# A linear-attention kernel: one round more in front of the tensor engine's loop

## The chip, the cores and the metric

The kernel runs on one core of a Trainium2 chip. Five engines work beside each other, each with its own list of instructions: the tensor engine (PE; its weight loads are shown apart as PEld), the vector engine (DVE), the scalar engine (ACT), GpSimd (POOL) and the sync engine (SP), which only starts transfers here. They wait for one another through semaphores. The metric is the device time of one execution in microseconds; before the change it is 1083.21 us, the median of three runs (1082.46 to 1086.68).

## The reference

Three computations follow each other: a recurrent attention with a state per head, a mixture of experts with one expert per token, and a dense layer. The change touches only the first.

```python
B, H, S, D = 4, 8, 768, 40
for t in range(S):
    y[:, :, t] = einsum('bhd,bhde->bhe', rt, state)
    Sa = einsum('bhde,bhe->bhd', state, at)
    state = state * wt[:, :, None, :] - einsum('bhd,bhe->bhde', Sa, bt) + einsum('bhd,bhe->bhde', vt, kt)
# then: expert_idx = argmax(x @ w_gate); out = gate * relu(x @ w1[e]) @ w2[e]
# then: (g @ w_out) with g = max(h, 0) + alpha * min(h, 0), h = x @ w_in
```

## The kernel before

The time axis is cut into chunks of 64 steps, 12 for each half of the batches, so there are 24 steps of work (`STEPS`). Within a chunk the recurrence becomes a set of small matrix products for 16 pairs of heads; between chunks a state of 40 by 40 per head is handed on. A first pass computes for each of the 24 chunks a product g1 and the blocks that have to be inverted. A second pass goes through the chunks again, in order, and carries the state.

On PE a product for all heads is one call of `heads` (L771): 16 matmuls on quarters of the array. The second pass is a loop (`pe.Fori`, L919) of 24 rounds with 17 such products. In the order of the body, by the names of what they produce: w in two parts (alpha_s from `swt`, `alpha` and `ax`; g2_v from `vtm` and `g2`), s, ktm, u, st in two parts, z, m1, sa, sat, a part of y, the rest of st, m2, the g2 product of the next chunk (`with_alpha(second)`, which makes the next round's g2), two further parts of y, and the picks. Between them PE waits, through `arrive`, for DVE and ACT, which move each result from the accumulators (banks BA to BD) to on-chip memory.

Since every round makes the g2 of the round behind it, the first g2 is made ahead of the loop: PE warms up with two large matmuls (`warm`, L842), waits for alpha (`s_alpha0`), computes the first g2 product, warms up with three more, waits for the gate's weights (`s_gw`) and enters the loop. The first round then waits for `ax`, a copy of half of alpha with the partition halves swapped, which two transfers of SP bring (L377), and for the g2 that DVE has masked (L481).

Of the kernel before, what the change touches and what calls it, by code (L numbers as in the profile page):

```python
# [16 lines left out]
BATCH, HEADS, SEQ, DIM = 4, 8, 768, 40  # L17
HALF = PARTS // 2
C = 64
# [16 lines left out]
def rows(i):  # L36
    return slice(HALF * i, HALF * i + HALF)

def live(i):  # L40
    return slice(HALF * i, HALF * i + DIM)
# [57 lines left out]
STEPS = 2 * NCHUNK  # L99
# [5 lines left out]
TR = 3  # L105
# [54 lines left out]
def attention(nc, inp, dram, keep):  # L160

    with ExitStack() as ctx:
        m_ = Memory(nc, ctx)
# [10 lines left out]
        alpha, second = (m_.sb(n, [PARTS, HS, C]) for n in ("alpha", "second"))  # L174
# [5 lines left out]
        btm, ktm, st = (m_.sb(n, [PARTS, HS, DIM]) for n in ("btm", "ktm", "st"))  # L180
        g2, m1, m2, sat, vt = (m_.sb(n, [PARTS, HS, C]) for n in ("g2", "m1", "m2", "sat", "vt"))
        rr = m_.sb("rr", [PARTS, HS + HP, C])
        vtm = m_.sb("vtm", [PARTS, HS + HP, DIM])
        inv = m_.sb("inv", [PARTS, HS, C])
        inv_in = ring("inv_in", 2, [PARTS, HS, B])
        w_tm, sa_tm, swt = (m_.sb(n, [PARTS, HS, DIM]) for n in ("w_tm", "sa_tm", "swt"))
# [8 lines left out]
        def late_part(n, **sizes):  # L195
# [23 lines left out]
        BA, BB, BC, BD = bank  # L219
# [14 lines left out]
        s_blk, s_tt = ([[m_.sem(f"{n}{s}_{part}") for part in range(GROUP)] for s in range(3)] for n in ("s_blk", "s_tt"))  # L234
        s_ax_vtm, s_vt_rr = (m_.sem(n) for n in ("s_ax_vtm", "s_vt_rr"))
        s_step, s_step_dve = m_.sem("s_step"), m_.sem("s_step_dve")
        s_set, s_suf, s_rw, s_wq, s_wc, s_second, s_alpha1, s_alpha0, s_alpha = (m_.sem(n) for n in (
            "s_set", "s_suf", "s_rw", "s_wq", "s_wc", "s_second", "s_alpha1", "s_alpha0", "s_alpha"))
        names = ("turned", "across", "joint", "g1", "bt", "w", "s", "u", "ktm", "z", "m1", "sa", "sat", "st", "g2", "m2", "y", "pick")
        did = {n: m_.sem("pe_" + n) for n in names}  # L240
        out_of = {n: m_.sem("ev_" + n) for n in names}
# [28 lines left out]
        def _(sp):  # L270
            def load_t(j):
                if j >= TR:
                    if j - TR < STEPS:
                        sp.wait_ge(s_alpha1, j - TR + 1)
                    elif j - TR == STEPS:
                        sp.wait_ge(s_alpha0, 1)
                    else:
                        sp.wait_ge(s_alpha, j - TR - STEPS)
                src = inp["wab"][j] if j < STEPS else inp["wak"][j - STEPS]
                sp.dma_start(t_in[j % TR][:, :], src).then_inc(s_t[j % TR], 16)  # L280

# [54 lines left out]
            def load_vt(k):  # L336
                if k >= 1:
                    sp.wait_ge(did["m1"], k)
                sp.dma_start(vt[:, :, :], inp["vt"][k]).then_inc(s_vt_rr, 16)
# [15 lines left out]
            for k in range(STEPS):  # L355
                load_t(k + TR)
                sp.wait_ge(out_of["g1"], k + 2)
                g, n = k // GROUP, k % GROUP
# [13 lines left out]
                if k == STEPS - 2:  # L372
                    load_vtm(0)
                    load_vt(0)
            sp.wait_ge(s_alpha0, 1)
            for h in two:
                sp.dma_start(ax[rows(h)], alpha[rows(1 - h), HP:HS, :]).then_inc(s_ax_vtm, 16)  # L377
            cross_wq(0)
# [26 lines left out]
        def _(dve):  # L405
# [42 lines left out]
            def scaled(j, sem):  # L448
                dve.tensor_tensor(second[:, :, :], in_of(j, 1), suf[j % 2][:, :, 2:WIDE], ALU.mult).then_inc(s_second, 1)
                dve.tensor_tensor(alpha[:, :, :], in_of(j, 0), wq[j % 3][:, :, 0:C], ALU.mult).then_inc(sem, 1)  # L450
# [44 lines left out]
            suffixes(STEPS)  # L495
            prefixes(STEPS)
            dve.wait_ge(did["bt"], STEPS)
            scaled(STEPS, s_alpha0)
            suffixes(STEPS + 1)
            dve.wait_ge(did["g2"], 1)  # L500
            masked(g2, BC).then_inc(out_of["g2"], 1)
# [139 lines left out]
        def _(act):  # L641
# [30 lines left out]
            for k in range(STEPS):  # L672
# [10 lines left out]
                m = k - AT_JOIN  # L683
# [31 lines left out]
                act.copy(off[:, :, B:C], off_all[:, k])  # L715

            def cross_alpha(k):
                act.wait_ge(s_alpha, k)
                act.wait_ge(did["w"], k)
                for h in two:  # L720
                    act.dma_start(ax[rows(h)], alpha[rows(1 - h), HP:HS, :]).then_inc(s_ax_vtm, 16)
# [37 lines left out]
        def _(pe):  # L759
            def arrive(sem, count):  # L760
                pe.wait_ge(sem, count)
                pe.sem_inc(s_settle, 1)

            def eye(h):
                return keep.eye[live(h), HALF * h:HALF * h + DIM]

            def heads(product, out, n, opens=True, closes=True, done=None):
                for i in range(HP):
                    for q, m in COMBOS:
                        row, to, rows_out, lhs, rhs = product(i, q, m)  # L770
                        last = pe.matmul(out[HALF * to:HALF * to + rows_out, row, n * i:n * i + n], lhs, rhs,  # L771
                                         start=opens and i == 0, stop=closes and i == HP - 1)
                if done is not None:
                    last.then_inc(did[done], 1)

            def slot(r, i):
                return HP * r + i

            def turned(src):
                return lambda i, q, m: (q ^ m, m, C, src[live(q ^ m), slot(m, i), :], eye(q ^ m))  # L780

            def with_alpha(src):
                return lambda i, q, m: (q ^ m, q, C, src[live(q ^ m), slot(m, i), :], alpha[live(q ^ m), slot(m, i), :])

            def at_m(t, i, q, m, part):
                return t[part, HS + i if q != m else slot(m, i), :]

            def from_s(rhs):
                return lambda i, q, m: (m, q, DIM, st[live(m), slot(q, i), :], rhs(i, q, m))

            def from_k(rhs):
                return lambda i, q, m: (m, q, DIM, ktm[rows(m), slot(q ^ m, i), :], rhs(i, q, m))

            def from_b(rhs):
                return lambda i, q, m: (m, q, DIM, btm[rows(m), slot(q ^ m, i), :], rhs(i, q, m))
# [33 lines left out]
            def picks():  # L829
                for p in range(QP):  # L830
                    for b in two:
                        for h in HEADS_OF_PAIR:
                            last = pe.matmul(BD[rows(b), h, PICK * p:PICK * p + PICK], yt[live(h), QP * b + p, :], keep.pick[live(h), p, :], start=True, stop=True)
                last.then_inc(did["pick"], 1)
# [5 lines left out]
            def warm(count):  # L840
                for _ in range(count):
                    pe.matmul(BB[:, 0, 0:HS * DIM], keep.ones[:, :], btm_all[:, 0].rearrange("q p e -> q (p e)"), start=True, stop=True)  # L842
# [68 lines left out]
            for n in ("across", "joint"):  # L911
                pe.wait_ge(out_of[n], JOINED + 1)
            pe.wait_ge(out_of["bt"], STEPS + 1)
            warm(2)
            pe.wait_ge(s_alpha0, 1)
            heads(with_alpha(second), BC, C, done="g2")
            warm(3)
            pe.wait_ge(keep.s_gw, 32)
            with pe.Fori(1, STEPS + 1) as i:  # L919
                arrive(s_ax_vtm, 48 * i)  # L920
                arrive(out_of["st"], i)
                heads(alpha_s, BA, DIM, closes=False)
                arrive(out_of["g2"], i)
                heads(g2_v, BA, DIM, opens=False, done="w")
                arrive(out_of["y"], i)
                heads(turned_state, BB, DIM, done="s")
                arrive(out_of["pick"], i)
                heads(turned(second), BD, DIM, done="ktm")
                arrive(out_of["w"], i)
                heads(u_product, BC, DIM, done="u")  # L930
                arrive(out_of["s"], i)
                arrive(out_of["ktm"], i)
                heads(from_s(lambda i, q, m: eye(m)), BD, DIM, closes=False)
                heads(from_k(lambda i, q, m: at_m(vtm, i, q, m, rows(m))), BD, DIM, opens=False, closes=False)
                arrive(out_of["u"], i)
                heads(low_part, BA, DIM, done="z")
                arrive(s_vt_rr, 32 * i)
                heads(m1_product, BB, C, done="m1")
                arrive(out_of["z"], i)
                heads(sa_product, BC, DIM, done="sa")  # L940
                heads(sat_product, BA, C, done="sat")
                arrive(out_of["m1"], i)
                heads(from_s(lambda i, q, m: at_m(rr, i, q, m, live(m))), BB, C, closes=False)
                arrive(out_of["sa"], i)
                heads(from_b(lambda i, q, m: sa_tm[rows(m), slot(q ^ m, i), :]), BD, DIM, opens=False, done="st")
                arrive(out_of["sat"], i)
                heads(m2_product, BA, C, done="m2")
                arrive(s_alpha, i)
                heads(with_alpha(second), BC, C, done="g2")
                heads(from_k(lambda i, q, m: m1[rows(m), slot(q, i), :]), BB, C, opens=False, closes=False)  # L950
                arrive(out_of["st"], i + 1)
                picks()
                arrive(out_of["m2"], i)
                heads(from_b(lambda i, q, m: m2[rows(m), slot(q, i), :]), BB, C, opens=False, done="y")
            pe.wait_ge(s_hot, 1)
            hot = one_hot[:, :, :].rearrange("q e t -> q (e t)")
            pe.matmul(c_bank[:, COUNT], keep.ones[:, :], hot, start=True, stop=True)
# [534 lines left out]
```

## Time and profile before

| | |
|---|---|
| runs, us | 1082.46, 1083.21, 1086.68 |
| profiled execution: span, us | 1081.6 |
| profiled execution: its own time | the page gives the span alone |
| busy: PE, PEld, DVE, ACT, POOL | 90%, 79%, 56%, 29%, 26% |
| mean granted clock of PE | 0.984 |

The span runs from the first to the last instruction of the profiled execution. In the slices, one digit is the busy share of a fortieth of the span (27 us) in tenths; PEclk is the clock that PE was granted, in tenths of the full one. The first pass fills the slices up to 137 us, the second pass the stretch from 145 to 385 us, then come the experts and the dense layer. A timeline row begins with the start in us and the duration of the group, merges equal instructions that follow each other (the number behind the x) and says in brackets how long the engine was idle ahead of it and what ended that. "issue" there means that nothing which the profile shows was waited for. In the profile a MATMUL of the build order counts as two matmuls (PE) and two weight loads (PEld).

### The profile page before, as it was taken

How to read it: one execution, taken by the hardware profiler on the slowest of the kernel's cores; microseconds unless marked ns; L12 is line 12 of the kernel's file. 1: busy time of each engine (PE TensorE's matmuls, PEld its weight loads, DVE VectorE, ACT ScalarE, POOL GpSimd, SP SyncE). 2: the span in 40 equal slices, each digit the busy share in tenths (PEclk: the TensorE clock that was granted, in tenths of full speed). 3: DMA queues.
4: the chain of work that ended last, by engine and by line, in shares of the span. 5: the costliest groups of instructions: out<-in, count | busy, mean ns of one | idle time of the engine just before them, and what ended most of it. 6: DMA issues, size and time to landing. Idle time of an engine off the chain costs nothing. (4 is left out here: it accounts for less than half of the span.)

```text
span 1081.6 us, 47466 instructions
## 1 busy us (share of the span) xinstructions
PE 974.9 (90%) x21177; PEld 853.5 (79%) x21178; DVE 605.9 (56%) x981; ACT 316.1 (29%) x737; POOL 285.7 (26%) x351
## 2 busy tenths in 40 slices
PE   3425879999999998999999999979999999999997
PEld 3425769889888866888878888848999999999997
DVE  8896957898988761111211111146656565655655
ACT  5434645655555500011010010031121222222211
POOL 1008989798910003116611100051101000000000
PEclk9999977999999989999999999999999999999999
DMA  6877656998888537996884544320010101010100
GB/s 230 227 176 213 212 162 196 248 262 254 255 248 260 159 116 252 318 307 216 249 274 160 163 160 162 117 79 25 25 25 25 25 1 25 1 25 2 25 1 25
DMA packets 119984, 159.61 MB, mean 148 GB/s; under 512 B 60164, under 2 KB 91028, under 8 KB 119540
## 3 DMA queue, kind: packets, MB, share of 16 engines
q1 hardware_dynamic: 105636, 125.12, 38.5%
q0 software_dynamic: 5824, 25.28, 7.8%
q10 hardware_dynamic: 8464, 8.43, 2.4%
q8 instruction: 36, 0.59, 0.2%
q14 instruction: 24, 0.20, 0.1%
HBM read 133.15 MB, written 19.23 MB: 141 GB/s over the span
## 5 line engine op out<-in xcount | busy, mean ns | idle before, releaser
L1102 DVE TENSOR_SCALAR ht<-h_bank 128x512 f32<-128x512 f32 x62 | 42.8, 691 | 233.4 <-PE h_bank L1079 233.3
L1365 ACT CAST g_hi<-g 128x512 fp32r<-128x512 f32 x96 | 59.6, 620 | 278.6 <-DVE g L1319 278.6
L1090 PE MATMUL y_bank<-w_all,ht 128*128 x496 | 140.4, 437 | 0.3 <-DVE ht L1102 0.3
L1090 PEld LDWEIGHTS y_bank<-w_all,ht 128*128 128x128 f32 x496 | 92.7, 192 | 35.6 <-issue 1.9
L1234 PE MATMUL y_bank<-w_out_hi,g_hi 128*128 128x320 f32 x380 | 118.0, 311 | 1.4 <-DVE g_lo L1299 1.4
L1079 PE MATMUL h_bank<-xt,w 128*128 128x128 f32 x992 | 119.0, 278 | 0.0
L1234 PE MATMUL y_bank<-w_out_hi,g_lo 128*128 128x320 f32 x380 | 117.5, 309 | 0.0
L1234 PE MATMUL y_bank<-w_out_lo,g_hi 128*128 128x320 f32 x380 | 117.3, 309 | 0.0
L1079 PEld LDWEIGHTS h_bank<-xt,w 128*128 128x128 f32 x992 | 113.1, 192 | 3.8
L1221 PE MATMUL h_bank<-xt_hi,w_in_hi 128*128 128x512 f32 x288 | 113.8, 395 | 0.5 <-DVE xt_hi L1282 0.5
L1221 PE MATMUL h_bank<-xt_hi,w_in_lo 128*128 128x512 f32 x288 | 112.6, 391 | 0.0
L1315 DVE TENSOR_SCALAR neg<-h_bank,slope 128x512 f32<-128x512 f32 x96 | 72.0, 750 | 67.1 <-PE h_bank L1221 66.9
L1299 DVE TENSOR_TENSOR g_lo<-g,g_hi 128x512 fp32r<-128x512 f32 x96 | 66.5, 693 | 65.9 <-ACT g_hi L1365 65.9
L127 POOL TENSOR_TENSOR solved<-solved,share 128x31 f32<-128x31 f32 (+15 forms) x124 | 98.3, 793 | 9.7
L771 PE MATMUL bank<-alpha,second 40*64 40x64 f32 x1568 | 45.4, 271 | 59.0 <-DVE alpha L450 57.5
L124 POOL TENSOR_TENSOR share<-solved,blk 128x31 f32<-128x31 f32 (+15 forms) x124 | 91.2, 736 | 9.7
L771 PEld LDWEIGHTS bank<-alpha,second 40*64 40x64 f32 x1568 | 39.2, 180 | 62.0 <-issue 62.0
L95 POOL DMA_INDIRECT x<-x_rows_mid,order x31 | 30.2, 974 | 178.1 <-DVE order L596 101.4
L1234 PEld LDWEIGHTS y_bank<-w_out_hi,g_hi 128*128 128x128 f32 x380 | 71.4, 188 | 6.4 <-DVE g_lo L1299 2.3
L1221 PE MATMUL h_bank<-xt_lo,w_in_hi 128*128 128x512 f32 x192 | 75.3, 392 | 0.0
L1234 PEld LDWEIGHTS y_bank<-w_out_lo,g_hi 128*128 128x128 f32 x380 | 71.4, 188 | 3.1
L1183 POOL DMA_INDIRECT x<-expert_out_mid,position x24 | 25.4, 1057 | 179.4 <-POOLq L979 91.6
(207 smaller groups left out, 1763.4 us busy)
## 6 DMA issues: line engine op xcount, KB each, us to landing
w<-w_in SPq DMA_DIRECT2D x31, 1024.0 KB, 5.9
t_in<-wab_in SPq DMA_DIRECT2D x24, 776.0 KB, 6.2
t_in<-wak_in SPq DMA_DIRECT2D x24, 776.0 KB, 6.7
w_all<-w_in POOLq DMA_DIRECT2D x8, 1280.0 KB, 8.9
rr<-rr_in SPq DMA_DIRECT2D x24, 384.0 KB, 3.3
w_rest<-w_in SPq DMA_DIRECT2D x62, 128.0 KB, 3.1
vt<-vt_in SPq DMA_DIRECT2D x24, 256.0 KB, 3.9
vtm<-vtm_in SPq DMA_DIRECT2D x24, 240.0 KB, 3.4
```

Source lines behind the costliest of these rows:

```text
L95: pool.indirect_dma_start(out=keep.x[tile % XRING][:, 0:FEAT], out_offset=None, in_=dram["x_rows"], in_offset=bass.IndirectOffsetOnAxis(ap ...
L124: link(eng.tensor_tensor(part, q[:, 0:j + 1, j:j + 1].to_broadcast(shape), h[:, j:j + 1, j + 1:B].to_broadcast(shape), ALU.mult))
L127: link(eng.tensor_tensor(rest, rest, part, ALU.subtract))
L771: last = pe.matmul(out[HALF * to:HALF * to + rows_out, row, n * i:n * i + n], lhs, rhs, start=opens and i == 0, stop=closes and i == HP - 1)
L1079: last = pe.matmul(h_bank[s][h][:, f * ET:(f + 1) * ET], w1[s][:, k, (FH * h + f) * PARTS:(FH * h + f + 1) * PARTS], xt[s][:, k, :], start ...
L1090: last = pe.matmul(y_bank[s][:, 0:FEAT], ht[s][:, f, :], w2[:, ds(e * W2 + f * FEAT, FEAT)], start=f == 0, stop=f == NF - 1)
L1102: dve.tensor_scalar(ht[s][:, FH * n:FH * n + FH, :].rearrange("q f t -> q (f t)"), h_bank[s][n][:, :], 0.0, None, ALU.max).then_inc(s_relu, 1)
L1221: last = pe.matmul(h_bank[j % 2][:, :], w[:, k, f * PARTS:(f + 1) * PARTS], x_part[b % 2][:, k, :], start=n == 0, stop=n == len(passes) - 1)
L1234: last = pe.matmul(y_bank[n][:, 0:FEAT], g_part[j % RING][:, n * PARTS:(n + 1) * PARTS], v[:, f, :], start=f == 0 and p == 0, stop=f == NF ...
L1299: dve.tensor_tensor(g_lo[j % RING][:, :], g[j % 2][:, :], g_hi[j % RING][:, :].bitcast(F32), ALU.subtract).then_inc(s_glo, 1)
L1315: dve.tensor_scalar(neg[j % 2][:, :], h_bank[j % 2][:, :], 0.0, keep.slope[:, f:f + 1], ALU.min, ALU.mult).then_inc(s_neg, 1)
L1365: act.copy(g_hi[j % RING][:, :], g[j % 2][:, :]).then_inc(s_ghi, 1)
```

## The change

The loop has a round 0 in front. The first g2 product is no longer written ahead of the loop: it is the one of round 0. Everything else in the body stands under `pe.If(i > 0)`, in five parts ahead of the g2 product and one behind it, whose Else holds the three warming matmuls and the wait for `s_gw`. The semaphore `s_alpha0` goes; its first count is now count 1 of `s_alpha`, and all waits on `s_alpha` count one higher.

```diff
-            warm(2)
-            pe.wait_ge(s_alpha0, 1)
-            heads(with_alpha(second), BC, C, done="g2")
-            warm(3)
-            pe.wait_ge(keep.s_gw, 32)
-            with pe.Fori(1, STEPS + 1) as i:
-                arrive(s_ax_vtm, 48 * i)
-                arrive(out_of["st"], i)
-                heads(alpha_s, BA, DIM, closes=False)
...
+            warm(5)
+            with pe.Fori(0, STEPS + 1) as i:
+                with pe.If(i > 0):
+                    arrive(s_ax_vtm, 48 * i)
+                    arrive(out_of["st"], i)
+                    heads(alpha_s, BA, DIM, closes=False)
+                    arrive(out_of["g2"], i)
+                    heads(g2_v, BA, DIM, opens=False, done="w")
+                    arrive(out_of["y"], i)
+                    heads(turned_state, BB, DIM, done="s")
+                with pe.If(i > 0):
+                    arrive(out_of["pick"], i)
+                    heads(turned(second), BD, DIM, done="ktm")
...
+                with pe.If(i > 0):
+                    arrive(out_of["sa"], i)
+                    heads(from_b(lambda i, q, m: sa_tm[rows(m), slot(q ^ m, i), :]), BD, DIM, opens=False, done="st")
+                    arrive(out_of["sat"], i)
+                    heads(m2_product, BA, C, done="m2")
+                arrive(s_alpha, i + 1)
                 heads(with_alpha(second), BC, C, done="g2")
...
+                with pe.If(i > 0):
+                    heads(from_k(lambda i, q, m: m1[rows(m), slot(q, i), :]), BB, C, opens=False, closes=False)
+                    arrive(out_of["st"], i + 1)
+                    picks()
+                    arrive(out_of["m2"], i)
+                    heads(from_b(lambda i, q, m: m2[rows(m), slot(q, i), :]), BB, C, opens=False, done="y")
+                with pe.Else():
+                    warm(3)
+                    pe.wait_ge(keep.s_gw, 32)
```

On SP, ACT and DVE only the semaphore changes:

```diff
-                    elif j - TR == STEPS:
-                        sp.wait_ge(s_alpha0, 1)
                     else:
-                        sp.wait_ge(s_alpha, j - TR - STEPS)
+                        sp.wait_ge(s_alpha, j - TR - STEPS + 1)
...
-            scaled(STEPS, s_alpha0)
+            scaled(STEPS, s_alpha)
...
-                act.wait_ge(s_alpha, k)
+                act.wait_ge(s_alpha, k + 1)
```

The order of PE's instructions ahead of the loop and at its head, in the kernel before (the product "alpha,second" is g2's, "btm_all,ones" the warming matmul, "swt,alpha" the first matmul of the body, and ISA one instruction that computes several registers at once):

```order
L771 MATMUL bank<-eye,second 64x40 x16
L842 MATMUL bank<-btm_all,ones 128x320 x2
L771 MATMUL bank<-alpha,second 64x64 x16
L842 MATMUL bank<-btm_all,ones 128x320 x3
L919 UNCONDITIONAL_BRANCH
L919 ISA
```

and in the changed one, at the same place:

```order
L769 MATMUL bank<-eye,second 64x40 x16
L840 MATMUL bank<-btm_all,ones 128x320 x5
L913 UNCONDITIONAL_BRANCH
L914 COMPARE_AND_BRANCH
L759 REGISTER_ALU
```

The g2 product has gone from here, the warming matmuls stand together, and the loop begins with a test in the place of the ISA instruction. The order at the end of the loop in the kernel before:

```order
L771 MATMUL bank<-alpha,second 64x64 x16
L771 MATMUL bank<-m,ktm 40x64 x16
L761 REGISTER_ALU
L833 MATMUL bank<-pick,yt 64x48 x16
L771 MATMUL bank<-m,btm 40x64 x16
L919 REGISTER_ALU
L919 COMPARE_AND_BRANCH
```

and in the changed one:

```order
L759 REGISTER_ALU
L769 MATMUL bank<-alpha,second 64x64 x16
L949 COMPARE_AND_BRANCH
L769 MATMUL bank<-m,ktm 40x64 x16
L831 MATMUL bank<-pick,yt 64x48 x16
L769 MATMUL bank<-m,btm 40x64 x16
L949 UNCONDITIONAL_BRANCH
L840 MATMUL bank<-btm_all,ones 128x320 x3
L955 UNCONDITIONAL_BRANCH
L913 REGISTER_ALU
L913 COMPARE_AND_BRANCH
```

A test stands behind the g2 product, and a jump over the Else ahead of the loop's own register instruction and test. In the middle of the body two products that followed each other now have a branch between them, in the changed kernel:

```order
L769 MATMUL bank<-eye,st 40x40 x16
L922 UNCONDITIONAL_BRANCH
L930 COMPARE_AND_BRANCH
L769 MATMUL bank<-vtm,ktm 40x40 x16
```

The jump there goes to the instruction that comes next; the test falls through in every round but round 0.

## Rows read from the trace of the kernel before

**Rows 1.** The page: span, and the slices of PE and of its granted clock.
```profile
span 1081.6 us, 47466 instructions
...
PE   3425879999999998999999999979999999999997
...
PEclk9999977999999989999999999999999999999999
```
**Rows 2.** Waits of PE: waited for, us in total, times, longest.
```profile
PE bank L771 <- issue: 10.5, 26, 3.1
```
**Rows 3.** Timeline of PE, 126 to 170 us: start, duration, engine, line, operation, count [idle].
```profile
137.82 2.47 PE L842 MATMUL bank<-btm_all,ones 128*128 128x320 f32 x4 [1.60 <-ACT btm_all L682]
140.22 1.13 PE L771 MATMUL bank<-alpha,second 40*64 40x64 f32 x32
141.28 2.75 PE L842 MATMUL bank<-btm_all,ones 128*128 128x320 f32 x6
145.21 0.22 PE L771 MATMUL bank<-swt,alpha 40*64 40x40 f32 x1 [1.18 <-DMA ax<-alpha]
...
145.67 0.68 PE L771 MATMUL bank<-vtm,g 64*64 64x40 f32 x32
...
148.12 0.44 PE L771 MATMUL bank<-vtm,ktm 64*40 64x40 f32 x26
151.62 0.36 PE L771 MATMUL bank<-vtm,ktm 64*40 64x40 f32 x5 [3.06 <-issue]
...
154.66 1.41 PE L771 MATMUL bank<-inv,w_tm 64*40 64x64 f32 x30
...
159.56 0.50 PE L771 MATMUL bank<-alpha,second 40*64 40x64 f32 x9 [0.57 <-issue]
...
162.65 0.31 PE L771 MATMUL bank<-swt,alpha 40*64 40x40 f32 x1
```
**Rows 4.** Windows: length, then busy per engine, granted clock, DMA share, GB/s.
```profile
150.00:152.00 2.00, 0.38 (x9) 0.30 (x12) 0.00 (x0) 0.00 (x0) 1.69 (x5) 0.50 0.21 45
...
172.00:176.00 4.00, 3.71 (x209) 3.58 (x202) 2.84 (x7) 3.60 (x11) 3.61 (x6) 0.78 0.43 126
```
**Rows 5.** Timeline of PE, 168 to 204 us.
```profile
173.58 0.74 PE L771 MATMUL bank<-alpha,second 40*64 40x64 f32 x32
...
175.99 0.22 PE L771 MATMUL bank<-swt,alpha 40*64 40x40 f32 x1 [0.29 <-issue]
...
183.10 0.68 PE L771 MATMUL bank<-alpha,second 40*64 40x64 f32 x32
...
185.44 0.22 PE L771 MATMUL bank<-swt,alpha 40*64 40x40 f32 x1 [0.29 <-issue]
```
**Rows 6.** DMA, PE's instruction queue: 137:146, 148:160, 160:380; packets, MB, share.
```profile
q8 instruction: 1, 0.02, 1.2%
...
q8 instruction: 3, 0.05, 1.7%
...
q8 instruction: 1, 0.02, 0.0%
```
**Rows 7.** Timeline of PE's weight loads, 8 to 155 us.
```profile
88.53 0.56 PEld L854 LDWEIGHTS bank<-share_dve,block_now 32*32 32x32 f32 x44 [0.75 <-issue]
...
92.57 0.45 PEld L854 LDWEIGHTS bank<-w_tm,across_now 32*16 32x16 f32 x45 [2.08 <-issue]
93.28 0.97 PEld L771 LDWEIGHTS bank<-alpha,second 40*64 40x64 f32 x32 [0.26 <-issue]
97.48 0.59 PEld L854 LDWEIGHTS bank<-share_dve,block_now 32*32 32x32 f32 x49 [2.08 <-issue]
102.70 0.50 PEld L854 LDWEIGHTS bank<-ktm,across_now 32*16 32x16 f32 x50 [3.74 <-issue]
103.80 0.98 PEld L771 LDWEIGHTS bank<-alpha,second 40*64 40x64 f32 x32 [0.60 <-issue]
```
**Rows 8.** Timeline of all engines, 200 to 212 us.
```profile
204.30 0.13 PEld L771 LDWEIGHTS bank<-swt,alpha 40*64 40x64 f32 x1 [0.42 <-issue]
```

More of the change, by code:

```diff
@@ L236, in attention @@
         s_step, s_step_dve = m_.sem("s_step"), m_.sem("s_step_dve")
-        s_set, s_suf, s_rw, s_wq, s_wc, s_second, s_alpha1, s_alpha0, s_alpha = (m_.sem(n) for n in (
-            "s_set", "s_suf", "s_rw", "s_wq", "s_wc", "s_second", "s_alpha1", "s_alpha0", "s_alpha"))
+        s_set, s_suf, s_rw, s_wq, s_wc, s_second, s_alpha1, s_alpha = (m_.sem(n) for n in (
+            "s_set", "s_suf", "s_rw", "s_wq", "s_wc", "s_second", "s_alpha1", "s_alpha"))
         names = ("turned", "across", "joint", "g1", "bt", "w", "s", "u", "ktm", "z", "m1", "sa", "sat", "st", "g2", "m2", "y", "pick")
@@ L374, in _ @@
                     load_vt(0)
-            sp.wait_ge(s_alpha0, 1)
+            sp.wait_ge(s_alpha, 1)
             for h in two:
@@ L913, in _ @@
             pe.wait_ge(out_of["bt"], STEPS + 1)
-            warm(2)
-            pe.wait_ge(s_alpha0, 1)
-            heads(with_alpha(second), BC, C, done="g2")
-            warm(3)
-            pe.wait_ge(keep.s_gw, 32)
-            with pe.Fori(1, STEPS + 1) as i:
-                arrive(s_ax_vtm, 48 * i)
-                arrive(out_of["st"], i)
-                heads(alpha_s, BA, DIM, closes=False)
[L923 to L948, printed above, removed]
-                heads(with_alpha(second), BC, C, done="g2")
[L950 to L954, printed above, removed]
@@ new lines, in _ @@
+            warm(5)
[11 more added lines that the diff above has]
+                    heads(turned(second), BD, DIM, done="ktm")
+                    arrive(out_of["w"], i)
+                    heads(u_product, BC, DIM, done="u")
+                    arrive(out_of["s"], i)
+                    arrive(out_of["ktm"], i)
+                    heads(from_s(lambda i, q, m: eye(m)), BD, DIM, closes=False)
+                with pe.If(i > 0):
+                    heads(from_k(lambda i, q, m: at_m(vtm, i, q, m, rows(m))), BD, DIM, opens=False, closes=False)
+                    arrive(out_of["u"], i)
+                    heads(low_part, BA, DIM, done="z")
+                    arrive(s_vt_rr, 32 * i)
+                    heads(m1_product, BB, C, done="m1")
+                with pe.If(i > 0):
+                    arrive(out_of["z"], i)
+                    heads(sa_product, BC, DIM, done="sa")
+                    heads(sat_product, BA, C, done="sat")
+                    arrive(out_of["m1"], i)
+                    heads(from_s(lambda i, q, m: at_m(rr, i, q, m, live(m))), BB, C, closes=False)
+                with pe.If(i > 0):
+                    arrive(out_of["sa"], i)
[3 more added lines that the diff above has]
+                arrive(s_alpha, i + 1)
+                heads(with_alpha(second), BC, C, done="g2")
+                with pe.If(i > 0):
+                    heads(from_k(lambda i, q, m: m1[rows(m), slot(q, i), :]), BB, C, opens=False, closes=False)
[6 more added lines that the diff above has]
+                    pe.wait_ge(keep.s_gw, 32)
```

## The prediction

> **What bounds the kernel now.** I read the page first: the engines' busy shares and the slices [rows 1]. The tensor engine (PE) carries 90% of the span, and its granted clock dips in one stretch of the first half, slices 6 and 7. Behind slice 16 PE is at nine tenths or more nearly throughout, and the later stages start from what attention leaves, so a shift of attention's end moves the end one for one. Next the list of waits for PE [rows 2]: 10.5 us under "issue", 26 times, one of them 3.1 us, in the helper that all small products share. The timeline of PE tells where they lie. The second pass begins at 145.21 [rows 3]. Its first round ends at 162.65 and its second at 175.99 [rows 3, 5]; every later one takes 9.45 us (175.99 to 185.44 [rows 5]). Two rounds took 30.78 where 18.90 would do: 11.9 us too much.
>
> The timeline shows why. At 148.56 PE stops inside one group of equal products, vtm,ktm, after 26 of 32 pairs, for 3.06 us with no wait in front of it; again for 0.57 us inside alpha,second after 22 pairs [rows 3]. The granted clock falls to 0.50 in the first stall, that is from 2.4 to 1.2 GHz, and is back in the window 172 to 176 [rows 4]. The DMA view names the cause: the queue that carries PE's instructions has one packet in 137:146, three in 148:160 and one in the 220 us behind, so the later rounds need none [rows 6]. The code arrives while it is first run, and then stays. The same happens in the first pass: stops inside groups resume at 88.53, 92.57, 97.48 and 102.70 [rows 7].
>
> How much code is one packet? The build order has 16 MATMULs where the trace has 32 loads of weights and 32 matmuls, so 64 instructions a group. From the stop in vtm,ktm to that in alpha,second lie 6 + 7x32 + 22 = 252 pairs, 504 instructions, with some 8 waits 512; and there are two such fetches between them, so one carries 256. A stop behind that in vtm,ktm (inv,w_tm stretched to 1.41 us [rows 3]) marks the one between.
>
> **The change part by part.** (1) *Round 0 loads the loop.* The first stop is 6x64 + 52 + 8 = 444 instructions behind the loop's head, so the head lies 68 into a block of 256. The g2 product (64 and its wait) leaves the place ahead of it, so the new head lies about 4 into a block. Counting parts of three, three, three, three and two groups, the skips land at about 200, 398, 595, 791 and 923, and the Else at 1185. Boundaries are at 252, 508, 764 and 1020. Each skip stays within the next block, and round 0 has to have four new blocks one after another, three of them before its g2 product, the fourth before its Else and the back edge.
>
> A block is asked for when the one ahead of it is entered. From entry to entry the trace has 4.04, 4.91 and 5.22 us in the first pass [rows 7], and two in 151.62 to 159.56, 3.97 each [rows 3]; a bare stop took 3.06. DMA traffic is light behind 145, so I take 4.0, and keep 3.06 and 5.22 as ends. PE reaches the head as it did the warm-up, at 137.8 [rows 3]. Four blocks: 153.8. Then the three warming matmuls of the Else: the four records from 137.82 took 2.47 us, thus six at 0.53, 3.2 us, since PE has then been idle twice. The first full round starts at 157.0 and not at 145.21: +11.8 us. What sat in the wait before (the ax transfer, DVE's mask on g2) is done by then. The back edge hides behind the warm-up.
>
> The Trainium skill speaks against the change here ("Runtime: NRT & Kernel Launch", section Instruction fetch mechanics): a taken branch to code that is not on chip costs a fetch before anything runs. It gives no time for one fetch, so the sum by it is the one above. The same section gives PE's instruction memory as 2048 instructions, which the one packet in 160:380 agrees with [rows 6]: the body of some 1200 stays.
>
> (2) *What no longer stalls.* Rounds 1 and 2 lose their stops and most of the slow clock: -11.9 us. But PE will be idle from about 143 to the g2 product near 150 and again until 154, longer than the stop that took the clock away before, so round 1 starts at the lower clock. Back it came 14.0 us behind the last stop in the old kernel (159.56 to about 173.6), and at the latest 7.9 us behind the start of the warm-up: alpha,second took 1.13 us at 140.22, like slow groups, and vtm,g 0.68 at 145.67 [rows 3]. From 153.8, less the 3.2 of warm-up, 4.7 to 10.8 us of the rounds are slow. From alpha_s to alpha,second a round takes 162.65 to 173.58 = 10.93 slow and 175.99 to 183.10 = 7.11 fast [rows 3, 5], so 35% of it is lost: 1.6 to 3.8, I take +2.5.
>
> (3) *Branches in all 24 full rounds.* Six tests that fall through, and one jump over the Else. The nearest rows are two transitions after a stop, where nothing was queued: without a branch PE's weight loads sat idle for 0.26 us (93.28), over a back edge for 0.60 (103.80) [rows 7]. The 0.34 pays for one taken compare-and-branch and one fused register instruction ("ISA" in the order). In the steady loop the back edge shows 0.42 of idle weight loads [rows 8]. After the change the fused instruction is gone from this loop, and a jump, a second test and a plain register instruction take its place. With the 0.34 halved, three branches and a small instruction make 0.56, +0.2 a round. Of the others, those ahead of the ktm product, of the z product, of the sa product and behind the g2 product stand where products of 64 columns or a wait hold the array back and the sequencer is ahead; the one between eye,st and vtm,ktm does not, for it comes right behind the wait for ACT's ktm: 0.1 or less. Taking half of that, 24 x 0.25 = 6; since the halving may charge too much, I take +5.0. Ends: -1 (the fused instruction was the dear one) and +14 (0.6 a round).
>
> The Trainium skill ("Advanced Engine Details and Errata", section Control Flow Timing) has 108 ns for a compare-and-branch and 51 for a jump. An estimate by that page: the edge costs the same as before and the one open test 0.1, so 24 x 0.1 = 2.4 us instead of 5.0. No row shows either alone.
>
> (4) *The rest.* SP, DVE and ACT keep their order; only the name and count of alpha's semaphore change. DVE makes g2's mask 8 to 10 us later and then its prefixes, which the second product of round 1 and later steps want well behind 157. The five warm-up matmuls in one piece stand before a wait that has long passed. The code behind the loop moves by 26 instructions; the blocks there come as before. I cost all this at nothing; if DVE's prefixes came late, a round would wait about 1 us, once.
>
> Sum: +11.8 + 2.5 - 11.9 + 5.0 = +7.4 us on the profiled span, 1089.0. The page gives for that execution the span alone, 1081.6; the median of the runs is 1.6 above it. Predicted: 1090.6.
>
> **The rivals.** *The blocks come faster* (3.06 each, as the bare stop): g2's block by 147, the last by 150.0, start at 153.2, +8.0 + 2.5 - 11.9 + 5.0 = +3.6, 1086.8. For it: in round 0 each block is asked for at once. Against: the other six intervals took 3.97 or more.
>
> *Two blocks are under way at a time and the wait of 137.8 to 145.2 covers them* (the faster side): its place is the stretch before 145.21, its price is that of the covered fetches. Then round 1 starts by 147, the clock holds, and +2 - 11.9 + 2.4 = about -7.5, 1075.7. It decides if round 1 starts before about 151. Against it: no two blocks are entered closer than 3.97 us apart where one waits for the other, and 137:146 has one packet [rows 6].
>
> *Branches in the open*: three of them each round at the full 0.34, 24.5 us; +2.4 + 24.5 = +27, 1110. Against: the back edge with its other instructions costs that only once today.
>
> *The change does not do what it says*: the skipped blocks are asked for but not kept, or are fetched again in round 1; stops and slow clock remain, +11.8 + 5.0 = +16.8, 1100.
>
> **How the numbers follow.** My forecast 0.50, faster blocks 0.19, covered blocks 0.12, open branches 0.08, no effect 0.11. Half a per cent, 5.4 us, is about what a measurement of this kernel can tell from no change: faster is below 1077.8, slower above 1088.6. Faster: the covered case and a tail, 0.13. Same: most of the faster-block case and the lower third of mine, 0.32. Slower: 0.55. The ends of mine are 4x3.06, a short warm-up and -1 (1076.7) and 4x5.22 with +3.8 and +14 (1105.8); the range that leaves out 2 in 10 is 1079 to 1102.
>
> **What would show it.** Instruction packets about 4 us apart from 139 to 152 and none in rounds 1 to 24; g2's mask on DVE near 151; alpha_s of round 1 near 157; no stop inside vtm,ktm; a granted clock of 0.50 that ends within 14 us behind 154; later rounds of 9.65 to 9.7 us instead of 9.45. I am wrong if round 1 starts before 151 or if the round's period moves by more than 0.5 us.

## The result: slower, inside the range, and dearer than forecast

The changed kernel takes 1100.47 us, median of four runs (1097.41 to 1112.57), against 1083.09 before; the ratio is 1.0178, with an interval of 1.0134 to 1.0222. The sign was forecast, and the time lies in the range of 1079 to 1102; but 1090.6 was forecast, and the loss is 17 to 19 us and not 7. The profiled execution took 1097.41 us, with a span of 1095.1, 13.5 more than before.

Three rows of the page answer to [rows 1]: span, PE's busy tenths, its granted clock. Of the two slices in which the clock dipped (the sixth and seventh, both 7), the seventh is now at 9; a single 8 further on was there before too.

```profile
span 1095.1 us, 47682 instructions
...
PE   3426768889889898999999999989999999999997
...
PEclk9999979999999998999999999999999999999999
```

The list of waits for PE (us in total, times, longest) answers to [rows 2]. "issue" in the shared helper went from 10.5 us to 26.1. One of the 27 is 8.35 long and one 1.66; the other 25 share some 16 us, about 0.65 each, where 24 back edges had 0.29 each before.

```profile
PE bank L769 <- DVE alpha L448: 55.1, 20, 13.6
PE bank L769 <- issue: 26.1, 27, 8.4
```

The timeline of PE around round 0 answers to [rows 3]: start, duration, group, count, idle time ahead of it.

```profile
135.91 4.56 PE L840 MATMUL bank<-btm_all,ones 128*128 128x320 f32 x10 [1.60 <-ACT btm_all L680]
148.83 1.14 PE L769 MATMUL bank<-alpha,second 40*64 40x64 f32 x32 [8.35 <-issue]
151.62 3.57 PE L840 MATMUL bank<-btm_all,ones 128*128 128x320 f32 x6 [1.66 <-issue]
155.12 0.33 PE L769 MATMUL bank<-swt,alpha 40*64 40x40 f32 x1
...
156.00 0.77 PE L769 MATMUL bank<-vtm,g 64*64 64x40 f32 x32
...
158.70 0.48 PE L769 MATMUL bank<-vtm,ktm 64*40 64x40 f32 x31
...
165.73 0.22 PE L769 MATMUL bank<-swt,alpha 40*64 40x40 f32 x1 [0.79 <-issue]
...
176.09 0.22 PE L769 MATMUL bank<-swt,alpha 40*64 40x40 f32 x1 [0.64 <-issue]
```

PE sits idle for 8.35 us, does the g2 product, waits again and warms up. Round 1 starts 19.2 us behind the first warming matmul (135.91 to 155.12); before it was 7.4 [rows 3]. Then the stops inside vtm,ktm and alpha,second are gone, as meant. Rounds 1 and 2 together, from vtm,g to vtm,g, take 20.5 us (10.19 and 10.35), where they took 30.8. But the later rounds take 10.02 us instead of 9.45:

```profile
186.56 0.68 PE L769 MATMUL bank<-vtm,g 64*64 64x40 f32 x32
...
196.58 0.68 PE L769 MATMUL bank<-vtm,g 64*64 64x40 f32 x32
```

The rows that answer to [rows 6], packets of PE's code in 137:141, 141:144, 144:147 and 147:151, one in each (a fifth follows at 152.2, and then none while the loop runs):

```profile
q8 instruction: 1, 0.02, 1.6%
...
q8 instruction: 1, 0.02, 2.2%
...
q8 instruction: 1, 0.02, 3.0%
...
q8 instruction: 1, 0.02, 1.5%
```

The windows that answer to [rows 4], of the changed kernel: the clock falls while PE waits for code and is full again at once behind the warm-up.

```profile
144.00:148.00 4.00, 0.00 (x0) 0.00 (x0) 0.00 (x0) 0.00 (x0) 3.31 (x10) 0.50 0.24 91
...
156.00:160.00 4.00, 3.84 (x250) 3.60 (x248) 1.88 (x3) 2.07 (x5) 3.69 (x5) 0.97 0.00 0
```

The back edge in the steady rounds, weight loads of the changed kernel, answers to [rows 8], 0.42 there:

```profile
206.10 0.13 PEld L769 LDWEIGHTS bank<-swt,alpha 40*64 40x64 f32 x1 [0.88 <-issue]
...
216.13 0.13 PEld L769 LDWEIGHTS bank<-swt,alpha 40*64 40x64 f32 x1 [0.77 <-issue]
```

### The profile page after: what moved, and what is told of

Same layout as the page of the kernel before. It is cut to its first block and busy times, and to the rows that moved or that the text cites. A ratio compares the mean times of both kernels' runs of the same rounds, so it can differ in the third digit from the quotient of the medians.

```text
span 1095.1 us, 47682 instructions
## 1 busy us (share of the span) xinstructions
PE 973.4 (89%) x21183; PEld 848.4 (77%) x21184; DVE 606.2 (55%) x981; ACT 315.6 (29%) x737; POOL 280.3 (26%) x351
## 5 line engine op out<-in xcount | busy, mean ns | idle before, releaser
L124 POOL TENSOR_TENSOR share<-solved,blk 128x31 f32<-128x31 f32 (+15 forms) x124 | 88.8, 716 | 9.7
```

Source lines behind the costliest of these rows:

```text
L124: link(eng.tensor_tensor(part, q[:, 0:j + 1, j:j + 1].to_broadcast(shape), h[:, j:j + 1, j + 1:B].to_broadcast(shape), ALU.mult))
```

## The experiments

"Period" is the time from one vtm,g to the next in rounds that nothing disturbs, read from the timeline; in such rounds it repeats to 0.01 or 0.02 us, far finer than a run's time. Kernels run once were run for their period. In kernels whose tests are on `go`, `go` is a register that holds 1, loaded from memory.

**The changed kernel again.**

> The changed kernel again, word for word, on the chip of the next three. Theory A (branches in every round are the loss): 1.012 to 1.025 of before, round period 10.0 us against 9.45. Theory B (the clock after round 0 is the loss in the slower executions): the profile taken here shows by chance either round 1 at full clock and a time near 1097, or a stretch of granted clock 0.50 in rounds 1 and 2 and 1103 or more.

1.0199 (1.0119 to 1.0279), period 10.02. The span was 1098.2, and round 1 took 14.26 us, not 10.19. The rows (start of round 1's second product, of its g2, of round 2):

```profile
158.15 1.07 PE L769 MATMUL bank<-vtm,g 64*64 64x40 f32 x32
168.35 1.08 PE L769 MATMUL bank<-alpha,second 40*64 40x64 f32 x32
171.95 0.22 PE L769 MATMUL bank<-swt,alpha 40*64 40x40 f32 x1 [0.78 <-issue]
```

Groups of 1.07 us are those of the slow clock. So the full clock right behind the warm-up was luck of the first profile: with the same code round 1 costs 4 us more in another execution. Theory A holds: the period is 10.02 in both profiles. Theory B holds in part: round 1 did run at the lower clock, but this execution took 1100.05 us and not 1103 or more, and the slower ones left no profile.

**All the tests, no round 0.**

```diff
+            warm(2)
+            pe.wait_ge(s_alpha, 1)
+            heads(with_alpha(second), BC, C, done="g2")
+            warm(3)
+            pe.wait_ge(keep.s_gw, 32)
-            with pe.Fori(0, STEPS + 1) as i:
-                with pe.If(i > 0):
+            with pe.Fori(1, STEPS + 1) as i:
+                with pe.If(go > 0):
```

> Round 0 is undone (first g2 ahead of the loop, loop from 1), all six tests and the jump over the Else stay, on a register that is always 1. Theory A (branches cost 0.57 us a round, round 0 is neutral): period 10.0, stops in round 1 and slow clock as before, so before + 24 x 0.57 = +13.7 us, about 1097. Rival (round 0's serial fetches are the loss, +10 us, and the branches little): period below 9.7, at most +5 us.

Period 10.02, as with round 0, and 1.0107 (1.0032 to 1.0183), +11.6 us, with 3.5 to 19.8 as its interval. The whole 0.57 us a round comes from branches that do not need a round 0 (six tests that fall through and one jump, the same in every round), and 24 rounds of it are 13.7 us. Rounds 1 and 2 took 26.3 us here, not 30.8; more on that below.

```profile
320.21 0.68 PE L771 MATMUL bank<-vtm,g 64*64 64x40 f32 x32
...
330.23 0.68 PE L771 MATMUL bank<-vtm,g 64*64 64x40 f32 x32
```

**Without the Else.**

```diff
-            warm(5)
+            warm(8)
+            pe.wait_ge(keep.s_gw, 32)
...
-                with pe.Else():
-                    warm(3)
-                    pe.wait_ge(keep.s_gw, 32)
```

> The changed kernel with the Else taken out: its three warming matmuls and the wait for the gate's weights stand ahead of the loop, so no round jumps over anything. If the jump is the dear one of the edge: gap from m,btm to the next alpha_s falls from 1.35 to about 1.0 us, period 9.7, -7 us against the changed kernel. If the two tests share the edge's cost: -0.1 us a round, -2 us. Round 1 follows round 0 without warm-up, so it starts 3.5 us earlier but at the lower clock: 10.9 instead of 7.1 us up to alpha,second, a wash.

Period 9.79: the jump over the Else costs 0.23 us a round, between the two guesses. 1.011 (1.0072 to 1.0148). Round 1 started 16.3 us behind the first warming matmul (134.04 to 150.35) and took 13.1 at the lower clock.

**One skip instead of five.** The four `pe.If(i > 0)` ahead of the ktm product, of vtm,ktm, of z and of btm are taken out, so that the first covers all.

> The changed kernel with one test instead of five ahead of the g2 product: round 0 jumps 920 instructions at once. Theory of blocks (256 instructions, fetched when entered or asked for): round 0 needs only two fetches, g2's block and maybe the next, so g2's product comes 6 us earlier, but the blocks between are missing in round 1 and it stops three times for about 3 us with the clock falling: rounds 1 and 2 together 28 to 32 us instead of 20.5. Rounds from 3 on show what the four inner tests cost: if 0.15 us or so, period 9.85; if they cost most, 9.6.

Period 9.89, so the four inner tests cost 0.13. The theory of blocks held: g2 came at 138.56, at once behind the warm-up, round 1 began at about 142.4, and then PE stopped where each missing block begins. The stops were shorter than the 3 us expected, but with the lower clock rounds 1 and 2 took 33.2 us, above the 28 to 32 expected. 1.0135 (1.0059 to 1.0212). The stops:

```profile
146.91 0.31 PE L769 MATMUL bank<-eye,second 40*64 40x40 f32 x4 [2.57 <-issue]
151.67 0.45 PE L769 MATMUL bank<-sa_tm,off 32*64 32x40 f32 x6 [1.95 <-issue]
159.68 0.54 PE L769 MATMUL bank<-m,ktm 64*40 64x64 f32 x10 [0.92 <-issue]
```

From the first to the second stop: 4 pairs left of eye,second, three whole groups (w_tm,inv, eye,st and vtm,ktm) and 26 of sa_tm,off, 4 + 96 + 26 = 126 pairs, 252 instructions with 4 waits, a block of 256 again.

**One test at the head.** The kernel before, and:

```diff
+                with pe.If(go > 0):
                     arrive(s_ax_vtm, 48 * i)
...
                     heads(turned_state, BB, DIM, done="s")
```

> The kernel before with one test added, ahead of alpha_s, on a register that is always 1 (so the fused register instruction at the loop's head becomes a plain one behind the test). Measured is the period of the steady rounds (9.45 before; 9.79 in the changed kernel without its Else). Theory A (what is not the jump over the Else nor the four inner tests is split evenly between this test and the one behind g2, 0.21 in all): 9.55. Rival (the test at the head is in the open and the one behind g2 hidden): 9.65 or more. If the fused instruction had been the dear one: 9.45 or less.

Period 9.68, +0.23: the rival. The steady gap grew from 0.29 to as much as 0.52. The added test comes with a change of the fused register instruction into a plain one; no run tells the two apart.

```profile
260.64 0.22 PE L773 MATMUL bank<-swt,alpha 40*64 40x40 f32 x1 [0.42 <-issue]
...
270.32 0.22 PE L773 MATMUL bank<-swt,alpha 40*64 40x40 f32 x1 [0.52 <-issue]
```

**One test behind g2.** The same around the last products of the body (m,ktm to m,btm), with no Else.

> The kernel before with one test added behind the g2 product and nothing to jump over. Theory A: 9.55. Rival (hidden, since products of 64 columns run there and the sequencer is ahead): 9.45 to 9.48.

Period 9.45, nothing: the rival again. A test costs 0.23 at the head (with the changed register instruction) and 0 here.

```profile
258.91 0.22 PE L773 MATMUL bank<-swt,alpha 40*64 40x40 f32 x1 [0.30 <-issue]
```

**That test with an Else that never runs.**

```diff
+                with pe.Else():
+                    warm(3)
```

> The kernel before with one test behind g2, as in f2_late_test (period 9.45), and an Else of three warming matmuls that never runs but has to be jumped over in every round. Theory A (the jump is 0.23 of the 0.57 by itself, taken from 10.02 against 9.79): period 9.68. Rival (the jump costs only on top of the test at the head): 9.50 or less.

Period 9.68: the jump costs 0.23 by itself.

```profile
258.81 0.22 PE L773 MATMUL bank<-swt,alpha 40*64 40x40 f32 x1 [0.50 <-issue]
...
268.53 0.22 PE L773 MATMUL bank<-swt,alpha 40*64 40x40 f32 x1 [0.53 <-issue]
```

**One test between s and ktm.** `pe.If(go > 0)` around ktm, u and the first half of st.

> The kernel before with one test, always true, between the s and the ktm product. Theory A (of the four inner tests this one carries all 0.13): period 9.58, the step from s to ktm 0.48 instead of 0.35. Rival (the 0.13 is spread over the four): 9.48.

Period 9.59, +0.14; the step from eye,swt to eye,second is 0.49 instead of 0.35:

```profile
260.33 0.52 PE L773 MATMUL bank<-eye,swt 40*40 40x40 f32 x32
260.82 0.68 PE L773 MATMUL bank<-eye,second 40*64 40x40 f32 x32
```

**The other three inner tests** (ahead of vtm,ktm, of z, of btm).

> The kernel before with the three tests ahead of vtm,ktm, of the z wait and of btm, always true. Theory A: 9.45, all three under cover. Rival (spread): 9.55.

Period 9.45: nothing, all three. The parts add up to 0.23 (head) + 0.14 (ktm) + 0 (three) + 0 (behind g2) + 0.23 (jump) = 0.60, against 0.57 measured with all of them.

**The head at the start of a block.**

```diff
+            with pe.If(go < 1):
+                warm(47)
             with pe.Fori(1, STEPS + 1) as i:
```

> The kernel before with 188 instructions in front of the loop that are never run (a body of 47 warming matmuls under a test on a constant register), so that the loop's head stands at the start of a block of 256. Theory of blocks: the block behind the head's is asked for at 142 while PE waits for ax, and not at 146; rounds 1 and 2 lose up to 4 us of their 30.8, rounds 3 to 24 stay at 9.45. So 0.995 to 0.998 of before, if the clock does not decide otherwise. Rival (where the head stands in a block is nothing): 1.000, stops inside vtm,ktm and alpha,second as before.

The theory lost here. 1.0048 (1.0011 to 1.0086), a little slower and not faster; rounds 1 and 2 took 33.8 us, later ones 9.45. The profile is of one of the slowest executions of this kernel (1097.56 us, median 1089.44), so the 33.8 is not typical of it. The first stop moved to where the boundary now is, so the head's place in a block does count, but the block was not there earlier: PE stood still for 3.99 us.

```profile
152.73 0.33 PE L773 MATMUL bank<-eye,second 40*64 40x40 f32 x2 [3.99 <-issue]
157.37 0.44 PE L773 MATMUL bank<-sa_tm,off 32*64 32x40 f32 x5 [1.28 <-issue]
```

Its packet was seen at 150.4, 1.7 us into the stop, although the block ahead had been entered by the start of the round at 146.8. Either the request waits for the transfers that start there, or it is made later than at the entry. That stays open.

**Round 0 at a lower price.** g2 is made ahead of the loop as in the kernel before; round 0 only skips:

```diff
             with pe.Fori(0, STEPS + 1) as i:
                 with pe.If(i > 0):        # alpha_s to eye,st
...
                 with pe.If(i > 0):        # vtm,ktm to m1
...
                 with pe.If(i > 0):        # z wait to rr,st
...
                 with pe.If(i > 0):        # btm to the end, g2 product included
```

> Round 0 at a lower price: g2 is made ahead of the loop as before, round 0 only skips, with four tests (at the head, ahead of vtm,ktm, of the z wait and of btm) and no Else. Theory (per-round branches are the loss, round 0 about neutral): period 9.6, no stops in round 1, which starts 13 to 14 us behind the first warming matmul (before: 7.4), rounds 1 and 2 together 19 to 24 us instead of 30.8: 0 to +6 us against before. Rival (serial fetches of round 0 are a loss by themselves): +8 us or more.

The time is the rival's: 1.0146 (1.0082 to 1.021), +15.8 us. The period, 9.66, and rounds 1 and 2, 23.9 us at the lower clock, are near what the theory said; what it had wrong is the start. Round 1 began 19.4 us behind the first warming matmul (136.68 to 156.09) and not 13 to 14: PE stood idle for 13.48 us while the blocks came.

```profile
156.09 0.30 PE L769 MATMUL bank<-swt,alpha 40*64 40x40 f32 x1 [13.48 <-issue]
```

**A round 0 that works while it loads.** The loop is turned: it begins ahead of the wait for z, and its second half is the first half of the next round.

```diff
+            with pe.Fori(0, STEPS + 1) as i:
+                with pe.If(i > 0):
+                    arrive(out_of["z"], i)
+                    heads(sa_product, BC, DIM, done="sa")
...
+                    heads(m2_product, BA, C, done="m2")
+                arrive(s_alpha, i + 1)
+                heads(with_alpha(second), BC, C, done="g2")
+                with pe.If(i > 0):
+                    heads(from_k(lambda i, q, m: m1[rows(m), slot(q, i), :]), BB, C, opens=False, closes=False)
...
+                with pe.If(i < STEPS):
+                    arrive(s_ax_vtm, 48 * i + 48)
+                    arrive(out_of["st"], i + 1)
+                    heads(alpha_s, BA, DIM, closes=False)
...
+                    heads(m1_product, BB, C, done="m1")
```

> A round 0 that works while it loads: the loop is turned, its head stands ahead of the wait for z. Round 0 skips sa to m2, does g2, skips the rest of the old round and then does the first half of round 1 (alpha_s to m1); the last round skips that half. Three tests a round, no Else, and the back edge lies where PE waits for z anyway. Theory (what counts is whether a branch stands in the open): period 9.45 to 9.6, since the old edge's 0.5 goes from ahead of alpha_s to a place with 0.2 to 0.3 of cover; two of the fetches of round 0 lie in the wait for ax, two stops are left, rounds 1 and 2 take 22 to 27 instead of 30.8. In all 0.992 to 1.000 of before. Rival (a back edge costs the same wherever it stands, and the serial fetches are a loss): 1.005 or more.

1079.44 us, 0.9963 of before (0.9934 to 0.9993): it beats both kernels, the one before by a little (4 us, where its own executions spread from 1074 to 1084), with three tests a round. The period is 9.31, below every other and below the 9.45 to 9.6 expected. Between m,btm and alpha_s, where the back edge stood, the step is 0.69 to 0.73 us instead of 0.95; ahead of the products that wait for z, where it stands now, about 0.9 instead of 0.77. Round 0 costs 8.5 us up to alpha_s (134.64 to 143.17), one more than before, and rounds 1 and 2 take 26.7, one less than the average of the old kernel worked out below. So round 0 is about even in this profile, and the gain is the period's: 24 x 0.14 = 3.4 us.

```profile
302.72 0.68 PE L769 MATMUL bank<-vtm,g 64*64 64x40 f32 x32
...
312.03 0.68 PE L769 MATMUL bank<-vtm,g 64*64 64x40 f32 x32
```

The beginning of its loop:

```profile
134.64 4.46 PE L840 MATMUL bank<-btm_all,ones 128*128 128x320 f32 x10 [1.60 <-ACT btm_all L680]
139.64 0.69 PE L769 MATMUL bank<-alpha,second 40*64 40x64 f32 x32 [0.53 <-issue]
143.17 0.22 PE L769 MATMUL bank<-swt,alpha 40*64 40x40 f32 x1 [2.84 <-issue]
...
148.16 0.38 PE L769 MATMUL bank<-eye,swt 40*40 40x40 f32 x9 [3.62 <-issue]
...
152.00 0.49 PE L769 MATMUL bank<-vtm,ktm 64*40 64x40 f32 x11 [0.81 <-issue]
```

## Why the prediction was wrong

*Step 1, round 0 loads the loop: right.* Four packets, one after another, then g2 behind the third and the Else behind the fourth. Predicted were 19.2 us from the first warming matmul to round 1 (137.8 to 157.0); measured 19.2, with 18.8 the second time. Two sizes in it were off and cancelled. Four blocks at 4.0, 16.0 us, came out at 15.7, but otherwise than I had it: the first packet comes 3.2 us behind the first warming matmul, the next three 3.2, 3.2 and 3.7 us apart, and PE goes on 2.4 us behind the start of the last. And the warm-up took 3.5 us, not 3.2: the row that I used, four matmuls in 2.47 us, is 0.62 for one and not 0.53.

*Step 3, the branches: this is the step that failed.* +5.0 us was taken, 24 x 0.57 = 13.7 came, at the end of the range I gave it (+14). The term is mis-sized, and the experiments show in which parts. I halved the 0.34 of [rows 7] among the instructions of the edge and let the added ones take +0.2 together; alone, the test at the head (with the fused register instruction turned into a plain one) costs 0.23, and the jump over the Else another 0.23. I put the test ahead of ktm under cover and the one ahead of vtm,ktm in the open; it is the other way round, 0.14 against 0. The changed kernel itself shows the same two places: in its steady rounds the step from m,btm over the back edge to alpha_s is 1.41 us where it was 0.95, the one from eye,swt to eye,second 0.48 where it was 0.35, and every other step is within 0.03 us of what it was. Before:

```profile
176.92 0.52 PE L771 MATMUL bank<-eye,swt 40*40 40x40 f32 x32
177.27 0.68 PE L771 MATMUL bank<-eye,second 40*64 40x40 f32 x32
```

and after:

```profile
177.01 0.52 PE L769 MATMUL bank<-eye,swt 40*40 40x40 f32 x32
177.49 0.68 PE L769 MATMUL bank<-eye,second 40*64 40x40 f32 x32
```

Why these places are dear and the others free is my reading, and no run shows it: between s and ktm the product is the short one of 40 columns (0.35 us a group instead of 0.46), where the sequencer would have no lead to spend; behind eye,st it would have one, since PE has just waited for ktm.

The estimate by the Trainium skill ("Advanced Engine Details and Errata", section Control Flow Timing), 2.4 us, was further off. Its 108 ns for a test does not reach the 0.23 at the head, and its 51 for a jump not the 0.23 of the Else; it comes nearest at the test ahead of ktm (0.14), and at four places a test cost nothing. Where they differ, the runs decide.

*Step 2, the stops and the clock: the mechanism right, the size from one execution.* I took -11.9 from the one profile of before and +2.5 for the slow clock that is left. In the profile of the changed kernel the balance is -10.2 with the added branches of two rounds in it and -11.4 without them (19.4 against 30.8), where -9.4 was predicted. But seven kernels of this study run round 1 with the old preface and an unpadded head (before, the ones with all tests, with the test at the head, behind g2, with the Else, at ktm, the other three). Less their extra period, their rounds 1 and 2 took 30.8, 25.1, 31.4, 27.2, 24.8, 25.1 and 30.6 us, 27.9 on average. Above 18.9 that is 9.0, not 11.9: the profile that I had was one of the dear ones. How long the clock stays at its lower level goes roughly with it, in the same order of the kernels: 24, 7, 21, 14, 7, 14 and 27 us; where it was low for 20 us or more, the two rounds took 30.6 to 31.4. With round 0 and all its parts, the two profiles have 19.4 and 23.1 when 0.57 a round is taken off, 0.5 and 4.2 above 18.9. Both lie outside the 1.6 to 3.8 that I gave; that their mean, 2.4, meets my 2.5 is luck. So on average round 0 gives back 9.0 - 2.4 = 6.6 us, and costs 11.8 up front: a loss of 5 by itself. That is rough, with two profiles on one side. The times of the runs put it higher: the changed kernel's +19.3 and +21.5 against +11.6 with the tests alone leave 8 to 10 us, with intervals of some 8 us on either side.

Put together with these sizes: +11.8 + 2.4 - 9.0 + 13.7 = +18.9 us, which agrees with the ratios of the two sets of runs (1.0178 and 1.0199, +19.3 and +21.5 us). Of the 11.5 us between this and my +7.4, 8.7 are step 3's and 2.8 are step 2's. In the profiled pair itself: -1.9 (the first pass happened to end earlier, 137.82 against 135.91) + 11.8 - 10.2 + 0.57 x 22 = 12.5 make +12.2 at the end of the attention stage (384.61 to 396.65 measured, +12.0), and the later stages add 1.5, which I did not look into.

*The rivals.* Faster blocks were nearer to the truth than my 4.0: the packets came 3.4 us apart on average, in both profiles. But the first one came late enough, and PE went on late enough behind the last, that the start that this rival gave, 15.4 us behind the first warming matmul, did not come (19.2 and 18.8). Covered blocks fell: PE had to wait for blocks one after another, and round 1 started far behind 151. "Open branches" was priced at three times 0.34 and had 0.08; what came lies between it and my forecast, and deserved more. "No effect" fell: no stop in round 1. The range ended at 1102, and the two medians lie inside it, but only just.

Two rows were read a little off: the list of [rows 3] leaves out single records, PE had done 27 of the 32 pairs of vtm,ktm at the stop, and round 2 began at 162.50, not 162.65. Neither changes the sum.

## What to carry to other kernels

A test that falls through in every round has no one price here, but that of its place: 0.23 us at the loop's head (with the register instruction that it changed), 0.14 in a row of short products, nothing at four other places. So try the back edge, and any test, where the engine waits anyway, which took the turned loop from 9.45 to 9.31 us a round, and let no Else follow a branch that runs every round: the jump over it cost 0.23. A first round that only skips, in order to load the code, pays for each block in series, and gave back less than it cost; with useful work between the fetches it came out about even. And take the size of a one-off loss from several executions: here two rounds with the same code cost 25 to 31 us.

## What the runs showed of the hardware that was not expected

- PE's code comes in pieces of 256 instructions (252 with 4 waits between two stops of the kernel with one skip), at 3.0 to 4.0 us from packet to packet in round 0 of the changed kernel, in both its profiles, and of the one without Else. A loop of some 1200 instructions stays: no packet came between 154 and 398 us in the changed kernel.
- The same code of the first pass ended anywhere between 133.25 and 139.79 us in the profiles of this study (start of the first warming matmul). The differences are already there at the last long stop of PE in the first pass, which ends between 97.94 and 105.10 us. So runs differ by several us ahead of all that the change touches; the kernel before ran between 1074 and 1092 us.
- The clock's return differs too: behind the same warm-up it was full at once in one execution (vtm,g 0.77 us at 156.00, a granted clock of 0.97 in the window 156 to 160) and in another low for a whole round (vtm,g 1.07 at 158.15, alpha,second 1.08 at 168.35). The low level lasted until 156.3 in the first and until 170.1 in the second. I found no difference in what PE did before: g2 in 1.14 and 1.13 us, a wait of 1.66 and 1.45, a warm-up of 3.57 in both.
